# A linear attention followed by two expert layers: the last head pair's division and fp16 split moved from GpSimd to VectorE and ScalarE

## The diff under test

The last pair leaves GpSimd's loop. VectorE multiplies numerator, scale and reciprocal in one operation, in place in `num`, for columns 0 to 383 after the first reciprocal and for columns 384 to 575 after the third. ScalarE casts each piece to the first fp16 part, and VectorE subtracts it for the second part. The waits for all 16 pairs become waits for 15 and for the new semaphore `last_split`. `gate_scale` now stands behind the two subtractions.

```diff
+        RECIP = (0, 4 * S // 6, 5 * S // 6, S)
+        LAST = ((0, RECIP[1]), (RECIP[1], S))
+        X_LAST = xT[:, :, H // 2 - 1, N - S:N]
@@ GpSimd, cut_x
                     i = b * (H // 2) + hp
                     u = hp % 2
+                    if i == PAIRS - 1:
+                        break
@@ TensorE
                 if j == 4:
-                    pe.wait_ge(xsplit_done, PAIRS)
+                    pe.wait_ge(xsplit_done, PAIRS - 1)
+                    pe.wait_ge(last_split, 1)
                     pe.wait_ge(gate_cut, 1)
@@ ScalarE
-            act.wait_ge(xsplit_done, PAIRS)
+            for n, (n0, n1) in enumerate(LAST):
+                act.wait_ge(last_scaled, n + 1)
+                act.activation(X_LAST[:, 0, n0:n1], num[:, 1, n0:n1], ACT.Copy).then_inc(last_hi, 1)
+            act.wait_ge(xsplit_done, PAIRS - 1)
+            act.wait_ge(last_split, 1)
             for j in range(FC):
                 hidden_rows(0, 0, j)
@@ VectorE
-            for g in range(GP):
-                invert(PAIRS - 1, g, 1)
+
+            def last_quotients(n):
+                n0, n1 = LAST[n]
+                dve.wait_ge(recip_done, GP * (PAIRS - 1) + (1, GP)[n])
+                dve.wait_ge(num_ready, 2 * PAIRS)
+                dve.scalar_tensor_tensor(out=num[:, 1, n0:n1], in0=num[:, 1, n0:n1], scalar=xsc[:, 0:1],
+                                         in1=den[:, 1, n0:n1], op0=ALU.mult, op1=ALU.mult).then_inc(last_scaled, 1)
+
+            invert(PAIRS - 1, 0, 1)
+            last_quotients(0)
+            invert(PAIRS - 1, 1, 1)
+            invert(PAIRS - 1, 2, 1)
+            last_quotients(1)
+            for n, (n0, n1) in enumerate(LAST):
+                dve.wait_ge(last_scaled, n + 1)
+                dve.wait_ge(last_hi, n + 1)
+                ins = dve.tensor_tensor(X_LAST[:, 1, n0:n1], num[:, 1, n0:n1], X_LAST[:, 0, n0:n1], ALU.subtract)
+            ins.then_inc(last_split, 1)
             gate_scale()
```

More of the change, by code:

```diff
@@ L228, in moe_attention_kernel @@
         xsplit_done = sem("xsplit_done")
+        last_scaled, last_hi, last_split = sem("last_scaled"), sem("last_hi"), sem("last_split")
         vpart_done = sem("vpart_done")
@@ L288, in moe_attention_kernel @@
         SPLIT = {1: 0, 2: 1, 3: 2, 4: 3}
-        RECIP = (0, 4 * S // 6, 5 * S // 6, S)
         SPAN = SLOTS // 4
```

## What the kernel has to compute

```python
def _attn_ref(q, k, v, w_phi):
    def phi(x):
        proj = np.einsum('bhsd,df->bhsf', x, w_phi)
        proj = proj - np.max(np.abs(proj), axis=-1, keepdims=True)
        return np.concatenate([np.exp(proj), np.exp(-proj)], axis=-1)
    q_p, k_p = (phi(q), phi(k))
    kv = np.einsum('bhsf,bhsd->bhfd', k_p, v)
    z = np.sum(k_p, axis=2)
    num = np.einsum('bhsf,bhfd->bhsd', q_p, kv)
    den = np.einsum('bhsf,bhf->bhs', q_p, z)[..., None] + 1e-06
    return (num / den).astype(np.float32)

def _moe_ref(x, w_gate, w1, w2):          # N, D, E, F = 2304, 512, 8, 1024
    logits = x @ w_gate
    P = np.exp(logits - logits.max())
    for _ in range(8):
        P /= P.sum(1, keepdims=True) + 1e-09
        P /= P.sum(0, keepdims=True) + 1e-09
        P *= N / E
    for e in range(E):
        out += P[:, e:e + 1] * (np.maximum(x @ w1[e], 0.0) @ w2[e])
    return out
```

## Baseline

| what | value |
|---|---|
| time, median of 3 runs | 2082.79 us (2082.35 to 2082.95) |
| the profiled execution's own time | 2086.45 us, span 2084.7 us |
| TensorE busy (PE) | 2040.1 us, 98% of the span |
| VectorE busy (DVE) | 1018.4 us, 49% |
| ScalarE busy (ACT) | 686.7 us, 33% |
| GpSimd busy (POOL) | 179.7 us, 9% |
| chain that ended last | PE 96%, DVE 2% |
| mean granted TensorE clock | 0.992 of full speed |

### One profiled run, no edit

How to read it: one execution, slowest core, us unless ns; L and a number is a source line. 1 busy time by engine, 2 the same in 40 slices (tenths; PEclk the granted TensorE clock), 3 DMA queues, 4 the chain that set the end, 5 groups by cost and what they waited for, 6 DMA issues and landing times.

```text
span 2084.7 us, 31677 instructions
## 1 busy us (share of the span) xinstructions
PE 2040.1 (98%) x12658; PEld 1210.5 (58%) x12658; DVE 1018.4 (49%) x1610; ACT 686.7 (33%) x1354; POOL 179.7 (9%) x183
## 2 busy tenths in 40 slices
PE   6999899999999999999999999999999999899998
PEld 5788655555555555555555555555555565567775
DVE  6888755544444444444444444444444432644343
ACT  3566443322322333322322333322323322222221
POOL 0553400000000000000000000000000000211110
PEclk9999999999999999999999999999999999999999
DMA  6233111122122112212211221122122240641600
GB/s 200 64 69 69 47 41 41 41 106 97 41 81 81 41 41 81 88 63 93 82 41 41 81 81 41 68 96 80 41 81 81 82 182 21 253 162 45 259 36 8
DMA packets 93103, 169.38 MB, mean 81 GB/s; under 512 B 60438, under 2 KB 60566, under 8 KB 89760
## 3 DMA queue, kind: packets, MB, share of 16 engines
q1 hardware_dynamic: 88960, 157.92, 21.5%
q0 software_dynamic: 4000, 9.45, 1.4%
HBM read 126.19 MB, written 44.83 MB: 82 GB/s over the span
## 4 chain that ended last, share of the span: by engine, by line
PE 96%; DVE 2%; issue 1%; DMA 0%; ACT 0%; POOL 0%; SPq 0%; POOLq 0%; DVEq 0%
PE ps L639 36%; PE ps L658 36%; PE ps L839 6%; PE ps L823 4%; PE ps L588 3%; PE ps L601 3%; PE ps L825 2%; PE ps L567 2%; PE ps L576 1%; PE ps L554 1%; PE ps L703 1%; PE ps L794 1%; DMA tau_sb<-in_moe_tau_dram 0%; PE ps L673 0%; DVE vmp L1155 0%
## 5 line engine op out<-in xcount | busy, mean ns | idle before, releaser
L639 PE MATMUL ps<-arena 128*128 128x384 f16 x4608 | 778.2, 327 | 3.6 <-ACT arena L939 3.4
L658 PE MATMUL ps<-arena 128*128 128x512 f16 x3456 | 772.2, 380 | 0.0
L639 PEld LDWEIGHTS ps<-arena 128*128 128x128 f16 x4608 | 451.5, 98 | 317.6 <-issue 4.0
L658 PEld LDWEIGHTS ps<-arena 128*128 128x128 f16 x3456 | 339.0, 98 | 393.0 <-issue 3.6
L935 ACT ACTIVATE arena<-ps 128x384 f32<-128x384 f32 x384 | 188.5, 491 | 1031.7 <-PE ps L639 1019.0
L1215 DVE TENSOR_TENSOR arena<-arena 128x384 f16<-128x384 f32 x384 | 214.2, 558 | 319.2 <-ACT arena L939 318.1
L1270 DVE SCALAR_TENSOR_TENSOR arena<-ps,wt,arena 128x512 f32<-128x512 f32 x126 | 94.6, 751 | 437.4 <-PE ps L658 437.0
L939 ACT ACTIVATE arena<-ps 128x384 f16<-128x384 f32 x384 | 185.9, 484 | 0.0
L1106 DVE TENSOR_REDUCE wg<-arena 128x1 f32<-128x1024 f32 x128 | 154.9, 1212 | 29.0 <-DMA arena<-in_moe_w_dram 28.9
L1122 DVE SCALAR_TENSOR_TENSOR arena<-arena,wsc 128x1024 f16<-128x1024 f32 x124 | 158.4, 1278 | 1.7 <-ACT arena L909 1.6
L909 ACT ACTIVATE arena<-arena,wsc 128x1024 f16<-128x1024 f32 x124 | 142.5, 1150 | 1.9 <-DVE wsc L1053 1.9
(11 more groups left out here) (199 smaller groups left out, 1190.9 us busy)
## 6 DMA issues: line engine op xcount, KB each, us to landing
arena<-in_moe_w_dram SPq DMA_DIRECT2D x32, 2048.0 KB, 9.6
split_weights<-arena SPq DMA_DIRECT2D x16, 2048.0 KB, 7.4
arena<-split_weights SPq DMA_DIRECT2D x8, 4096.0 KB, 13.7
arena<-in_q_dram SPq DMA_DIRECT2D x16, 288.0 KB, 3.5
arena<-in_k_dram SPq DMA_DIRECT2D x16, 288.0 KB, 3.9
arena<-in_v_dram SPq DMA_DIRECT2D x1, 4608.0 KB, 15.0
x_rows<-arena SPq DMA_DIRECT2D x18, 256.0 KB, 2.4
arena<-in_v_dram SPq DMA_DIRECT2D x32, 128.0 KB, 2.3
```

The source lines that it names most:

```text
L639: last = pe.matmul(o, ring[:, slot, sw, FF * c + 128 * j:FF * c + 128 * j + 128], xT[:, sx, c, BLK * blk:BLK * blk + BLK], start=(n == 0), ...
L658: last = pe.matmul(ps[:, Y_PS + tt, :], hbuf[:, blk % 2, sh, f, 128 * tt:128 * tt + 128], ring[:, slot, 2 + sw, D * f:D * f + D], start=(n ...
```

## Measured

Change in run time: -0.31%.

The changed kernel takes 2076.62 us (median of 20 runs, 2074.88 to 2079.41). The kernel before takes 2083.13 us beside it (20 runs, 2079.77 to 2085.33). The ratio is 0.9969, with a 95% interval of 0.9963 to 0.9976: 6.5 us, or 0.31%, faster. The predicted time was 2075.8 us.

A forecast was written before the change was run, and what follows sets the result against it. GpSimd's chain was taken to hold TensorE up: 3.4 us of idleness plus two half-clock steps of 1.9 us made 7.2, less 0.2 for matrix cuts, 7.0 us gained. Predicted 2075.8 us, between 2074.2 and 2079.2.

The forecast's parts named there:

- The path: Last head pair: VectorE and ScalarE replace GpSimd's chain; first hidden rows near 254.6 us, before TensorE's 254.88, ending 3.4 us idle.
- The engines' durations: Last pair's quotients: VectorE's 384-column product about 0.5 us, ScalarE's cast equally long, second product near 252.9, subtractions near 253.7.
- The gate weights: Moved behind the last pair's new chain, ending between 255.3 and 256.3 us, still before their use at 256.9.
- The second matrix's cuts: VectorE's cuts before the first output matmuls: last ends near 272.7 us, just as TensorE wants it; 0.2 us taken off.
- The feared slower ending: Before the first output matmuls: delayed cuts idle TensorE and the clock falls, costing over 8 us, about 2087.5; slower chance 0.02.
- The sum: Whole gain: 3.4 us idleness plus two steps saving 1.9 each, 7.2 us, less 0.2 for cuts, 7.0 us.
- two steps of 1.9 us at half clock: Hidden steps behind TensorE's gap: 4.02 us each at low clock against 2.11, saving 1.9 each if the clock stays up.

## Looking back

### Why the prediction was right

Main cause. In the kernel before, GpSimd's four operations for the last head pair held ScalarE and, through it, TensorE: TensorE stood idle for 3.4 us, and its granted clock then fell to 0.50, the lower of its two levels (1.2 GHz instead of 2.4). The change ends the idleness, and with it the half clock. From the first hidden matmul to the first output matmul the kernel takes 25.47 us instead of 32.72, and the whole kernel 2076.62 us instead of 2083.13. With the gap filled by 15 matmuls on constants and nothing else changed, the clock stayed at 1.00 and that stretch took 28.89 us. With 3.54 us of idleness put back into the changed kernel, the stretch was 32.93 us and the time 2083.63 us, so all of the gain was gone.

Point by point:

- **The path.** The prediction put the new chain ahead of TensorE's need: ScalarE's first hidden rows about 0.3 us before TensorE has finished its first 48 matmuls. In the trace after, the rows are out at 254.30 us, 0.1 us before the 48 matmuls end, and TensorE's fifth chunk follows the fourth with no idle time between the matmuls; its weight load waited 0.34 us. The path was right, with less to spare than forecast.
- **The engines' durations.** An estimate of 0.5 us for the fused product of 384 columns measured 0.62, and the cast 0.52. Product, cast and subtraction of all 576 columns in one piece end 2.4 us after the last reciprocal, where GpSimd's four operations end 5.3 us after they begin. For one like operation, the subtraction of 576 columns, VectorE took 0.76 us and GpSimd 1.28. The Trainium skill's page "GPSIMD Engine Reference", section "Engine selection", gives elementwise work on a tile to VectorE; by that the trace agrees.
- **The gate weights.** They moved behind the subtractions and were forecast to end between 255.3 and 256.3 us, harmlessly. They ended at 254.56, in 1.3 us instead of 2.5, mostly since a one-column product took 0.16 us where it had taken 1.14 beside GpSimd's work. In the three traces of the kernel before, this product began during GpSimd's multiplication of 576 columns and ended 0.01 to 0.02 us behind it (253.40 and 253.38 us in the first). Put ahead of the subtractions, the gate weights cost 1.08 us of the stretch, so their place matters.
- **The second matrix's cuts.** The prediction said that they would be ready near 272.7 us, just when TensorE wants them, and took 0.2 us off for it. The last cut ended at 271.81 us and TensorE's weight load waited 0.18 us for it. That was the closest of the terms: any further delay on VectorE would have held TensorE up. The feared slower ending, a gap at this place with the clock falling behind it, did not come; its price, over 8 us and a time of 2087.5, was not worked out from any row, and the predicted 2075.8 with 8 us on top would make about 2084.
- **The sum.** 3.4 us of idleness and two steps of 1.9 us at half clock made 7.2 us, less the 0.2 us for the cuts 7.0, and the traces of the pair differ by 7.25 us. Yet the median of 20 runs gained 6.5 us. The term that the traces do not bear out as a constant is the half clock, which was taken as the same in every execution from the one trace at hand. Two more traces of the unchanged kernel before gave 32.74 us and 30.23 us for the stretch, with two slow steps and with only one. A trace with a short half clock leaves 4.8 us to gain (30.23 - 25.47), one with a long half clock 7.3; three traces of before and three of after differ by 6.4 us in the mean. A mixture of both lengths would therefore give about the measured 6.5 us, but how often each length comes was not counted, so this account is likely and not shown. It was in part luck that the trace read for the prediction had the long one: from the short one the same sum would have made 4.8 us, about 2078.0. The mean clock of whole runs varies too: of 68 timed runs of the kernel before, the 8 with a mean granted clock of 0.994 or 0.995 took 2077.7 to 2082.0 us, and the 22 with 0.990 or 0.991 took 2082.8 to 2085.8. The clock is below full in other places as well (0.86 to 0.91 between 1740 and 1800 us in all 14 traces), so these figures do not say which place made the difference.
- **The pieces.** In the traces, splitting into two column pieces is worth 0.40 us of 7.25 (25.87 us for the stretch with one piece), and the move to other engines the rest. On GpSimd the same two pieces gave 0.08 us less idleness, because eight operations took 6.4 us where four took 5.3. The timed difference between one piece and two, 2079.03 us in one batch of runs and 2076.62 in another, is larger than 0.40 us and stays open.

### What to carry to other kernels

Price an idle gap of TensorE with what the clock does behind it: here 3.4 us of idleness cost 4.8 to 7.3 us of the traced stretch, and 1.0 us cost 1.1 (though 2.6 us by the times, which stays open). Before moving work off a slow engine, check what else uses the receiving one: here VectorE's later cut of a weight matrix came 0.2 us after TensorE's weight load could have used it. A trace shows one execution; where the clock is part of the sum, take several of the same kernel before fitting a number to it.

### What the runs showed of the hardware

- The granted clock fell behind 2.11 us of TensorE idleness in the one trace that had it, did not fall behind 1.04 and 0.36 us in the one trace of each, and fell in all six traces with 2.11 us or more of it left empty. The Trainium skill's page "TensorE: Matmul & The Clock Gate", section "Why this matters for your kernels", advises against long idle gaps between bursts of matmuls. For the gaps of 3.3 to 3.5 us the traces agree; the page sets its mark above the 2.11 us that were enough here, and there the measurement decides.
- The half clock had two lengths: 10.2 us in the kernel before's first trace (fallen near 257.3, back near 267.5) and in two others, 3.4 us in its third and in two others. In the short cases it fell only after TensorE had resumed work (near 259.6 when work resumed at 258.92; near 259.0 when it resumed at 258.28; near 257.9 when it resumed at 257.30). In the long cases it fell during the gap, 0.9 to 1.0 us before work resumed.
- Fifteen matmuls of constants, 3.40 us busy, kept the clock at 1.00 through a gap that otherwise brought it down.
- The start of the program varies by itself: in the 12 traces that had the first 48 hidden matmuls unsplit they began between 244.28 and 247.79 us. What follows the first output matmul varied too, from 1801.8 to 1805.4 us in all 14 traces. Differences of 1 us between kernels are read in the stretch and not in the span.
